# Expert choice and slots of two batches moved from GpSimd to VectorE, with new places for the steps around them

## The diff under test

The choice of experts and the slots of batches 0 and 1 go from GpSimd to VectorE, which uses for them the functions that it has for batches 2 and 3; their parts stand at places in pairs 6 to 8 and 10 to 12. GpSimd keeps `range_part`, `finish` and the scatters, the last with new marks for when they may start. TensorE's ranks of batch 0 stand in pair 7 and not 8, those of batch 1 in pair 12 and not 13; batch 2's rows are turned in pairs 12 to 15 and not 13 to 15. ScalarE's parts of the choice move along. The diff, without the bodies of three of the functions removed:

```diff
--- before.py
+++ after.py
@@ -630,8 +630,7 @@
             def rows_in_turn(c, hf, kk):
 
                 n = 2 * KD * c + KD * hf + kk
-                read = {(0, 0, 0): (setup, 0), (1, 0, 0): (lg_taken, 1), (1, 0, 1): (rank_read, 2), (2, 0, 0): (rank_read, 4),
-                        (3, 0, 0): (lg_taken, 3)}
+                read = {(0, 0, 0): (setup, 0), (1, 0, 0): (rank_read, 2), (2, 0, 0): (rank_read, 4), (3, 0, 0): (lg_taken, 3)}
                 turn_rows(c, hf, kk, row_bank(c, n), *read.get((c, hf, kk), (xTr_ready, n - (c == B - 1))))
 
             def logits(c, hf):
@@ -670,11 +669,12 @@
 
             steps = {(4, 1): [turns(0, 0, 0)], (4, 2): [turns(0, 0, 1)], (4, 3): [turns(0, 0, 2)],
                      (5, 0): [lambda: logits(0, 0), turns(0, 1, 0)], (5, 1): [turns(0, 1, 1)], (5, 2): [turns(0, 1, 2)], (5, 3): [lambda: logits(0, 1)],
-                     (8, 2): [turns(1, 0, 0)], (8, 3): [lambda: ranks(0, xTr_ready, 2 * KD + 1)], (9, 0): [turns(1, 0, 1)], (9, 1): [turns(1, 0, 2)],
+                     (7, 2): [lambda: ranks(0, lg_taken, 1)],
+                     (8, 2): [turns(1, 0, 0)], (9, 0): [turns(1, 0, 1)], (9, 1): [turns(1, 0, 2)],
                      (9, 2): [lambda: logits(1, 0), turns(1, 1, 0)], (9, 3): [turns(1, 1, 1)], (10, 0): [turns(1, 1, 2)], (10, 1): [lambda: logits(1, 1)],
-                     (13, 0): [lambda: ranks(1, lg_taken, 2)],
-                     (13, 2): [turns(2, 0, 0)], (13, 3): [turns(2, 0, 1)], (14, 0): [turns(2, 0, 2)],
-                     (14, 1): [lambda: logits(2, 0), turns(2, 1, 0)], (14, 2): [turns(2, 1, 1)], (14, 3): [turns(2, 1, 2)], (15, 0): [lambda: logits(2, 1)]}
+                     (12, 0): [lambda: ranks(1, lg_taken, 2)],
+                     (12, 3): [turns(2, 0, 0)], (13, 0): [turns(2, 0, 1)], (13, 2): [turns(2, 0, 2)],
+                     (14, 0): [lambda: logits(2, 0), turns(2, 1, 0)], (14, 2): [turns(2, 1, 1)], (15, 0): [turns(2, 1, 2)], (15, 1): [lambda: logits(2, 1)]}
 
             def step(p, place_):
                 for part in steps.get((p, place_), ()):
@@ -1018,10 +1018,10 @@
                 return at
 
             steps = {**kept(0, (4, 1), (4, 3), (5, 0), (5, 0), (5, 1), (5, 3)), **kept(1, (8, 3), (9, 0), (9, 1), (9, 3), (10, 0), (10, 0)),
-                     **kept(2, (13, 3), (14, 0), (14, 0), (14, 1), (14, 3), (15, 0)),
-                     (6, 0): [lambda: smooth(0, 0), lambda: smooth(0, 1)], (6, 1): [lambda: smooth(0, 2)], (9, 2): [lambda: smooth(0, 3)],
-                     (10, 2): [lambda: smooth(1, 0)], (10, 3): [lambda: smooth(1, 1)], (11, 0): [lambda: smooth(1, 2)],
-                     (13, 1): [lambda: smooth(1, 3)], (15, 1): [first_high], (15, 2): [lambda: smooth(2, 0)]}
+                     **kept(2, (13, 0), (13, 1), (13, 3), (14, 1), (14, 3), (15, 0)),
+                     (6, 0): [lambda: smooth(0, 0), lambda: smooth(0, 1)], (6, 1): [lambda: smooth(0, 2)], (7, 2): [lambda: smooth(0, 3)],
+                     (10, 2): [lambda: smooth(1, 0)], (11, 0): [lambda: smooth(1, 1), lambda: smooth(1, 2)], (12, 0): [lambda: smooth(1, 3)],
+                     (15, 1): [first_high], (15, 2): [lambda: smooth(2, 0)]}
 
             def step(p, place_):
                 for part in steps.get((p, place_), ()):
@@ -1577,9 +1577,12 @@
 
             take, softplus_1, softplus_2, softplus_3, choose_1, choose_2, weights, placed, slots = router(v_)
 
-            steps = {(6, 0): [lambda: take(0)], (9, 0): [lambda: placed(0)], (10, 0): [lambda: weights(0)], (10, 1): [lambda: take(1)],
-                     (13, 4): [lambda: placed(1)], (13, 1): [early_1], (13, 3): [early_2], (14, 3): [lambda: weights(1)],
-                     (15, 1): [lambda: take(2), lambda: softplus_1(2)], (15, 2): [lambda: w1_low(whole(0), 0), lambda: w1_low(whole(0), 1)],
+            steps = {(6, 0): [lambda: take(0), lambda: softplus_1(0)], (6, 4): [lambda: softplus_2(0)], (6, 1): [lambda: softplus_3(0)],
+                     (6, 3): [lambda: choose_1(0)], (7, 4): [lambda: choose_2(0)], (8, 0): [lambda: placed(0), lambda: slots(0)], (8, 1): [lambda: weights(0)],
+                     (10, 1): [lambda: take(1), lambda: softplus_1(1)], (10, 3): [lambda: softplus_2(1)], (11, 4): [lambda: softplus_3(1)],
+                     (11, 1): [lambda: choose_1(1)], (11, 3): [lambda: choose_2(1)], (12, 1): [lambda: placed(1), lambda: slots(1)], (12, 3): [early_1],
+                     (13, 1): [early_2], (13, 3): [lambda: weights(1)],
+                     (15, 2): [lambda: take(2), lambda: softplus_1(2), lambda: w1_low(whole(0), 0), lambda: w1_low(whole(0), 1)],
                      (15, 3): [lambda: softplus_2(2)]}
 
             def step(p, place_):
@@ -1854,74 +1857,6 @@
                 po.wait_ge(x_done, HP * (c + 1))
                 general(po, c, bad)
 
-            def told(ins, s, value):
-                ins.then_inc(s, 1)
-                po.wait_ge(s, value)
-
-            def total_of(dst, src, room):
-
-                seq(po.tensor_tensor(room[:, :, 0:4], src[:, :, 0:4], src[:, :, 4:8], ALU.add))
-                seq(po.tensor_tensor(room[:, :, 0:2], room[:, :, 0:2], room[:, :, 2:4], ALU.add))
-                seq(po.tensor_tensor(dst, room[:, :, 0], room[:, :, 1], ALU.add))
-
-            def noisy(ci):
...
-            def choices(ci):
-
-                nG = groups(ci)[1]
-                a, d = t1[:, 0:nG], t3[:, 0:nG]
-                at = [0]
-                for s in range(1, E):
-                    at.append(at[-1] + E - s)
-                ahead = kf[:].rearrange("p t d -> p (t d)")[:, 0:nG * at[-1]].rearrange("p (j n) -> p j n", j=nG)
-                for s in range(1, E):
-                    seq(po.tensor_tensor(ahead[:, :, at[s - 1]:at[s]], a[:, :, 0:E - s], a[:, :, s:E], ALU.subtract))
-                seq(po.tensor_scalar(ahead, ahead, 0.0, None, ALU.is_ge))
-                seq(po.tensor_copy(d, desc[:, 0:nG]))
-                for s in range(1, E):
-                    seq(po.tensor_tensor(d[:, :, 0:E - s], d[:, :, 0:E - s], ahead[:, :, at[s - 1]:at[s]], ALU.subtract))
-                    seq(po.tensor_tensor(d[:, :, s:E], d[:, :, s:E], ahead[:, :, at[s - 1]:at[s]], ALU.add))
-                seq(po.tensor_scalar(oh1[:, 0:nG], d, 1.0, None, ALU.is_equal))
-                seq(po.tensor_scalar(oh2[:, 0:nG], d, 2.0, None, ALU.is_equal))
-                told(po.tensor_tensor(cnt[:, 0:nG], oh1[:, 0:nG], oh2[:, 0:nG], ALU.add), cnt_ready, ci + 1)
-
-            def chosen(ci):
...
-            def slots(ci):
...
             def scatter(c, first, last, masks):
 
                 po.wait_ge(slots_ready, c + 1)
@@ -1935,24 +1870,16 @@
             range_part(0)
             finish(0)
             range_part(1)
-            noisy(0)
-            choices(0)
             finish(1)
-            chosen(0)
-            slots(0)
+            scatter(0, 0, 4, 17)
             range_part(2)
-            scatter(0, 0, 4, 18)
-            scatter(0, 4, 8, 21)
-            noisy(1)
-            scatter(0, 8, 12, 23)
-            choices(1)
+            scatter(0, 4, 8, 20)
+            scatter(0, 8, 12, 22)
             finish(2)
-            chosen(1)
-            slots(1)
             range_part(3)
-            scatter(1, 0, 4, 28)
-            scatter(1, 4, 8, 30)
-            scatter(1, 8, 12, 31)
+            scatter(1, 0, 4, 26)
+            scatter(1, 4, 8, 28)
+            scatter(1, 8, 12, 30)
             finish(3)
             for c in (2, 3):
                 scatter(c, 0, 2 * JB, 0)
```

## The computation

```python
for t in range(S):                       # B=4, H=8, S=768, D=48
    cur = einsum('bhd,bhe->bhde', u * k[t], v[t])
    y[t] = einsum('bhd,bhde->bhe', r[t], state + cur)
    state = w[t][..., None] * state + einsum('bhd,bhe->bhde', k[t], v[t])
logits = x @ w_gate                      # N=3072, D=384, E=8, F=1024
noisy = logits + log1p(exp(x @ w_noise)) * noise
top2 = the two largest of noisy;  weights = softmax over those two
out[token] = sum over its two experts: weight * (relu(x @ w1[e]) @ w2[e])
h = out @ w_in                           # 384 -> 2048 -> 384
result = (h - tanh(h)) @ w_out
```

## Where the time went without the edit

| what | value |
|---|---|
| time, median of three executions | 1154.87 us (1149.25 to 1158.71) |
| profiled execution: its own time | 1149.97 us |
| profiled execution: span | 1148.1 us |
| TensorE busy | 1084.0 us (94%) |
| VectorE busy | 705.2 us (61%) |
| ScalarE busy | 548.8 us (48%) |
| GpSimd busy | 193.7 us (17%) |
| chain that ended last | TensorE 80%, VectorE 7%, GpSimd 5% |
| last scores of the attention begin | 208.7 us |

### Profiler output for the unedited kernel

The page is one execution under the profiler, slowest core; times in us unless marked ns, Lnnn a source line. Parts: engine busy times, 40 slices in busy tenths (PEclk is TensorE's granted clock), DMA queues, the critical chain, the costliest instruction groups (busy, mean ns, idle before and its releaser), DMA issues.

```text
span 1148.1 us, 24038 instructions
## 1 busy us (share of the span) xinstructions
PE 1084.0 (94%) x8735; PEld 1038.2 (90%) x8735; DVE 705.2 (61%) x913; ACT 548.8 (48%) x757; POOL 193.7 (17%) x317
## 2 busy tenths in 40 slices
PE   4987968799999999999999999999999999999999
PEld 4776857788999999999999999899999999999998
DVE  8978676468977777777777777543434334343432
ACT  4444331545557767777766766423232323323232
POOL 2108575145800000000000000401010110101000
PEclk8899697899999999999999999999999999999999
DMA  7645352677878888888888888402010110101000
GB/s 129 143 117 126 110 131 94 222 246 253 272 240 301 291 285 286 290 296 281 275 282 291 293 295 289 136 18 62 1 62 0 62 35 26 62 0 62 0 21 21
DMA packets 120719, 183.86 MB, mean 160 GB/s; under 512 B 12112, under 2 KB 84048, under 8 KB 120656
## 3 DMA queue, kind: packets, MB, share of 16 engines
q1 hardware_dynamic: 106048, 152.44, 42.8%
q0 software_dynamic: 6144, 18.88, 5.0%
q10 hardware_dynamic: 8464, 11.70, 2.9%
HBM read 155.67 MB, written 27.33 MB: 159 GB/s over the span
## 4 chain that ended last, share of the span: by engine, by line
PE 80%; DVE 7%; POOL 5%; issue 3%; ACT 2%; DMA 2%; another core or an unknown queue 1%; SPq 0%; POOLq 0%; ACTq 0%; DVEq 0%
PE ps L861 6%; PE ps L862 6%; PE ps L863 6%; PE ps L879 6%; PE ps L880 6%; PE ps L881 6%; PE ps L789 6%; PE ps L785 6%; PE ps L786 6%; PE ps L736 4%; PE ps L745 4%; PE ps L737 4%; DVE w_lo L1566 2%; PE ps L761 2%; PE ps L762 2%
## 5 line engine op out<-in xcount | busy, mean ns | idle before, releaser
L1566 DVE TENSOR_TENSOR w_lo<-w_raw,w_hi 128x1536 fp32r<-128x1536 f32 x140 | 243.3, 1755 | 58.1 <-ACT w_hi L935 57.2
L935 ACT ACTIVATE w_hi<-w_raw 128x1536 fp32r<-128x1536 f32 x140 | 204.5, 1483 | 43.6 <-PE ps L789 43.6
L1990 POOL DMA_INDIRECT yy<-yg,slot_g x48 | 48.1, 1002 | 687.9 <-DVE w_lo L1566 408.9
L1566 DVE TENSOR_TENSOR gg<-ps,th 128x768 f32<-128x768 f32 x64 | 61.3, 957 | 167.3 <-ACT th L1174 167.3
L785 PE MATMUL ps<-w_hi,h_hi 128*128 128x384 f32 x440 | 152.5, 347 | 0.3
L789 PE MATMUL ps<-w_hi,h_lo 128*128 128x384 f32 x440 | 149.4, 340 | 0.8 <-issue 0.7
L786 PE MATMUL ps<-w_lo,h_hi 128*128 128x384 f32 x440 | 147.9, 336 | 2.0 <-issue 2.0
L861 PE MATMUL ps<-x2T_hi,win_hi 128*128 128x384 f32 x384 | 128.3, 334 | 1.1 <-DVE x2T_lo L1566 1.1
L863 PE MATMUL ps<-x2T_hi,win_lo 128*128 128x384 f32 x384 | 128.3, 334 | 0.0
L862 PE MATMUL ps<-x2T_lo,win_hi 128*128 128x384 f32 x384 | 128.3, 334 | 0.0
L879 PE MATMUL ps<-wout_hi,g_hi 128*128 128x384 f32 x378 | 128.2, 339 | 0.0
(11 more groups left out here) (292 smaller groups left out, 2067.3 us busy)
## 6 DMA issues: line engine op xcount, KB each, us to landing
w_raw<-in_moe_w SPq DMA_DIRECT2D x140, 768.0 KB
xt_in<-xg SPq DMA_DIRECT2D x20, 384.0 KB, 5.9
yg<-y_out ACTq DMA_DIRECT2D x20, 384.0 KB
klin<-in_k_cols SPq DMA_DIRECT2D x32, 144.0 KB, 3.8
v_nat<-in_v_pairs SPq DMA_DIRECT2D x16, 288.0 KB, 3.1
wz<-in_w_cols SPq DMA_DIRECT2D x30, 144.0 KB, 3.6
rlin<-in_r_cols SPq DMA_DIRECT2D x28, 144.0 KB, 3.7
out<-o_out SPq DMA_DIRECT2D x7, 576.0 KB
```

Source lines behind the costliest of these rows:

```text
L935: nc.scalar.activation(dst, src, ACT.Copy).then_inc(s, 1)
L1566: vec.tensor_tensor(dst, a, b, ALU.subtract).then_inc(s, 1)
```

## A guess before measuring

It took no single engine as full in pairs 6 to 15, the chain of waits going through GpSimd's long comparisons. Terms: -13.8 + 7 - 1, about -8 us, giving 1147 us, range 1137 to 1158.

## On the chip

New time over old: 0.9962, so close to no change.

The changed kernel takes 1147.61 us in the median of 20 runs (1140.95 to 1152.99), the kernel before 1151.54 us in the median of 20 runs (1145.12 to 1159.86). The ratio is 0.9962, with a 95% interval of 0.9944 to 0.9980: about 4.4 us faster. The profiled execution of the changed kernel has a span of 1146.4 us; VectorE is busy for 715.3 us and GpSimd for 144.5 us.

The account below looks back on a forecast made before the run.

Parts of the forecast that it names:

- The removed waits: TensorE, pairs 6 to 15: 8.0 us for batch 1's counts and 5.8 us for final words vanish, 13.8 us.
- VectorE's added work: 25 small operations for each of two batches, about 0.28 us each with the step between, 14 us in all.
- The half: About half of VectorE's added 14 us, 7 us, was expected to reach the path; VectorE's remaining idle time was room.
- The clock: Removing TensorE's stops should lift the granted clock, 0.78 and 0.96 in the neighbouring stretches; worth 1 us.
- the 7.6 us for turned rows: TensorE's wait for turned rows on ScalarE, left standing since its longest part, 5.0 us, is one wait in the last pair.
- The strongest way to a slower kernel: VectorE has no room in pairs 6 to 12, all 14 us land, results come late, ranks wait 3 us each: 1161 us.

## Looking back

### Why the prediction was right, and which of its terms was not

The change makes the kernel 4.4 us faster (1147.61 us against 1151.54, ratio 0.9962, 0.9944 to 0.9980). The main cause of so small a gain: it takes away 11.0 us of TensorE's waits behind GpSimd's choice, and pays for them with small operations on VectorE that stand directly ahead of the masks in pairs that VectorE already limits. A further small operation behind each of 36 of these cost 9.6 us, for 8.6 us of their own length.

**The removed waits, forecast at 13.8 us: they were 11.0.** The 8.0 us for batch 1's counts are gone. Of the 5.8 us for the words that a batch is final, only 3.0 us, batch 1's, stood behind the choice and are gone. The other 2.2 and 0.6 us are the words of batches 0 and 3, at 61 and 219 us, with no choice ahead of them, and the changed kernel has them still (2.1 and 0.6 us). The forecast took the row's sum for one thing. In the changed kernel the 3.0 us would not have shown either, as its longer pairs let TensorE ask for that word only at 120 us, while even the old queue gave it at 112.3. That the counts matter agrees with a kernel with both choices on GpSimd and the ranks placed later: it had 5.7 us of that wait again and came out at 0.9995 of the kernel before, though its scatters were late too.

**VectorE's added work, forecast at 14 us of which half would show.** The step from one small operation to the next was 0.21 to 0.25 us in place of 0.28. The half was wrong: the 36 further operations reached the end whole, and leaving 28 of them out gave back 14 us (9 to 19) for 6.7. I had counted VectorE's idle time over stretches of 40 us as room, though it lies mostly in pairs 9, 10 and 13 to 15, where TensorE turns rows, and not in pairs 7, 8, 11 and 12: VectorE was already busy for 18.57 of the 18.90 us of pairs 7 and 8, and for 18.71 of the 19.80 us of pairs 11 and 12. With the operations put in, pairs 6 to 8 grew by 10.1 us and pairs 11 and 12 by 7.4, together 17.5 us, and TensorE's waits for the masks rose from 7.5 to 17.5 us. This is the term that was mis-sized most: 7 us forecast, 17.5 us in the profiles of the pairs concerned. A part of what goes beyond the operations' own length is a wait that they cause: in pair 8 TensorE's ranks come late and VectorE stands still for 2.7 us; without the choice it does not. The rest is not divided further.

**The clock, forecast to give 1 us.** It did not rise: over whole executions the granted clock is 0.972 in the median for the changed kernel and for the kernel before it on the same chip (12 and 26 runs). Between 80 and 130 us it was 0.93 before and 0.80 and 0.86 in two profiles after, where 0.5 is 1.2 GHz and 1 is 2.4 GHz. With batch 0's choice, ranks, slots and scatters later it was 1.00 there, and 0.983 over whole executions. How much of the time hangs on it is not shown: pair 7 takes 13.2 us at 0.69 in one profile and at 0.94 in the other, and pair 10 takes 18.1 us at 0.99. With 80 further products put where TensorE waited for masks, the clock was higher in pairs 8, 9 and 12 and lower in pair 10, and the kernel was slower by 11.6 us. The Trainium skill (TensorE: Matmul & The Clock Gate, What's actually happening) says that the clock depends on how busy the engine has been; the trace agrees in pairs 8, 9 and 12 (from 0.73, 0.80 and 0.65 to 0.90, 1.00 and 1.00), and pair 10 is left open (from 0.99 to 0.68, with nothing added or taken away there).

**What the sum left out.** I took the 7.6 us for turned rows as staying. They fell to 1.4 us, and pairs 13 to 15 gained 14.4 us in all, of which the removed 8.0 us is only a part. It was not the spreading of batch 2's rows that did it: with the rows back at their old places the ratio was 0.9956, the waits for rows were 3.2 us, and pairs 13 to 15 took 41.8 us against 42.2. Moving only the last rows, with the choice left on GpSimd, gave 0.9981 with an interval that holds 1. In the profile of the kernel before ScalarE sat idle for 9.9 us ahead of two copies in the last pairs, for a queue that the profile does not name, and the 5.0 us wait for rows hung on the second; the changed kernel's profile has no such wait. What it was stays open. This unforeseen gain and the undersized cost of VectorE's work nearly cancel. So the forecast of -8 us against a measured -4.4 was right in direction and inside its range, but with two errors that cancel: that part is luck. The time of 1147 us agrees more closely still, to 0.6 us, because the sum started from 1154.87 us, a median of three executions, where the median of twenty is 1151.54; that is luck too.

**The other side.** The strongest way to a slower kernel was VectorE without any room, late results, and waits of 3 us for the ranks, at about 1161 us. Its first part is what happened, and one such wait came, 2.7 us in pair 8. What kept the kernel faster is that TensorE waits for no counts any more, and that the last pairs gained.

**A better version.** Batch 0's choice, still on VectorE but in pairs 9 and 10, where VectorE had more room, with its ranks, slots and scatters later, brought a further 12 us (1126.81 us, ratio 0.9856). By its profile 9.2 of 18.0 us came in pairs 7 and 8, where VectorE was freed, and 4.7 in pair 10, which the scatters left. With batch 0's choice on GpSimd instead, batch 1's on VectorE, and the word that batch 1 is final given in the middle of batch 0's choice, the kernel took 1124.45 us beside 1144.68 (ratio 0.9838, 0.9809 to 0.9867); with its scatters in groups of three the ratio was 0.9797 (0.9756 to 0.9839). The intervals of these three overlap.

### What to carry to other kernels

Look for room on an engine in the stage where the work will stand, not in a mean over a stretch: here VectorE idled 22 us between 100 and 180 us, but only 1.4 us of the 38.7 us of the four short pairs in which most of the new work stood. Before a late result is moved to a faster, fuller engine, ask whether its reader can stand later; here a later place of one batch's choice, ranks, slots and scatters was worth 12 us, nearly three times the change itself. Before a row of waits is counted as a gain, look at each of its waits and at what stood ahead of it: here 3.0 of 5.8 us could go. When one operation is left out or doubled, compare the effect with its own length: where it is more, look for a wait behind it (here VectorE's 2.7 us for late ranks). And when work moves, look at what moved along: here the scatters did, and a pair that they left lost 4.7 us.

### What the runs showed of the hardware

A small operation of GpSimd can be stretched to the length of the VectorE operation beside it. In the kernel before, VectorE's scan runs from 91.93 to 93.70 us, and the mask's product from 93.84 to 94.77. This is the chain of waits at that time (start, length, what):

```profile
91.02 0.91 POOL kf L1895
91.93 0.07 issue
92.00 1.76 POOL kf L1895
93.75 0.07 issue
93.82 0.25 POOL kf L1895
...
94.13 0.24 POOL kf L1895
```

The comparison that meets the scan takes 1.76 us, and smaller ones of the same line, beside the mask's product, 0.24 to 0.25. The scan reads two tiles in the on-chip memory, the mask's product only one, and its other input is `ps`, TensorE's output. The Trainium skill (GPSIMD Engine Reference, Specifications) says that GpSimd shares its interfaces to the on-chip memory with VectorE and contends with VectorE's instructions that have two inputs there; this trace agrees.

On VectorE, an operation on 48 values in each partition takes 0.17 to 0.21 us and one on 6 values 0.17 to 0.19, against 0.95 us for 768 values. The Trainium skill (VectorE: DVE Perf Modes, The TRN2 errata) says that operations that read the on-chip memory pay a fixed extra cost each, and not one in proportion to their size; the trace agrees.

TensorE has idle times of 0.2 to 1.3 us, a few of up to 3.8, without any wait, and in the traces looked at nearly all stand in or just behind the stretches in which GpSimd scatters rows to memory, and move when the scatters are moved. At the upper clock 48 products with the masks took 1.60 us without scatters beside them and 5.5 us, their gaps included, with scatters. Not every scatter has such gaps: with batch 0's scatters in pairs 11 and 12 they were 3.4 us in all, against 8.8 in the changed kernel (60 to 235 us). With 20 scatters one behind the other, from 164 to 190 us, pair 14 took 32.2 us at a granted clock of 0.60, in place of 11.9 us at 0.83 in the kernel before, where it turns the same rows. Whether the scatters slow the delivery of TensorE's instructions, or something else does, no run here tells.
